# Gate preparation of an attention kernel in whole operations of 1152 columns, from the third slot on

### What does this kernel compute?

```python
mag = np.sqrt(a_re * a_re + a_im * a_im)
scale = np.minimum(mag, 0.999) / (mag + 1e-06)
a_re_n, a_im_n = (a_re * scale, a_im * scale)
for t in range(S):                      # B, H, S, D = 4, 8, 768, 48
    ar, ai = (a_re_n[:, :, t, :, None], a_im_n[:, :, t, :, None])
    new_re = ar * S_re - ai * S_im
    new_im = ar * S_im + ai * S_re
    kv = np.einsum('bhd,bhe->bhde', k[:, :, t], v[:, :, t])
    S_re, S_im = (new_re + kv, new_im)
    y[:, :, t] = np.einsum('bhd,bhde->bhe', q[:, :, t], S_re)
```

### Which lines change?

A helper `piece(w, i)` says what the i-th piece of preparation w covers. For w of 0 and 1 nothing changes. For every later one, pieces 0 and 1 are empty, and piece 2 covers all 1152 columns and raises the semaphores by as much as three parts did. The calls stay where they are in each engine's order, so the whole operation stands where the third part stood. `spread` needs fewer scratch areas and is put into six operations for all columns, and the count of linked operations in a turn of the loop is the constant `TURN`.

```diff
+        def piece(w, i):
+            if isinstance(w, int) and w < 2:
+                return PARTS[i], 1, i
+            return (slice(0, DC), GRP, GRP - 1) if i == GRP - 1 else (None, 0, 0)
...
             def squares2(w, par, i):
-                x = PARTS[i]
+                x, k, i = piece(w, i)
+                if x is None:
+                    return
                 act.wait_ge(s["prodd"], GRP * w + i + 1)
-                act.activation(gre[:, par, x], tp[:, 0, x], ACT.Square).then_inc(s["sq2"], 1)
-                act.activation(gim[:, par, 0, x], tp[:, 1, x], ACT.Square).then_inc(s["sq2"], 1)
+                act.activation(gre[:, par, x], tp[:, 0, x], ACT.Square).then_inc(s["sq2"], k)
+                act.activation(gim[:, par, 0, x], tp[:, 1, x], ACT.Square).then_inc(s["sq2"], k)
...
-                def scale(i):
-                    x = PARTS[i]
+                def scale(part):
+                    x, k, i = piece(w, part)
+                    if x is None:
+                        return
                     dve.wait_ge(s["r0"], GRP * w + i + 1)
...
                 def spread(part):
-                    gr, k_, n = 2 * CU, HALF // BLK - 1, BLK - 1
+                    x, parts, _ = piece(w, part)
+                    if x is None:
+                        return
+                    gr, k_, n = 2 * CU * parts, HALF // BLK - 1, BLK - 1
...
-                    for x in range(2):
-                        for c in range(2):
-                            (link if x and c else mark)(dve.tensor_tensor(m[x][c], now[c], was[x], ALU.mult))
-                    mark(dve.tensor_tensor(now[0], m[0][0], m[1][1], ALU.subtract))
-                    link(dve.tensor_tensor(now[1], m[0][1], m[1][0], ALU.add))
-                    dve.nop().then_inc(s["prodd"], 1)
+                    mark(dve.tensor_tensor(m[0], now[0], was[0], ALU.mult))
+                    mark(dve.tensor_tensor(m[1], now[1], was[1], ALU.mult))
+                    link(dve.tensor_tensor(m[2], now[0], was[1], ALU.mult))
+                    link(dve.tensor_tensor(now[0], now[1], was[0], ALU.mult))
+                    link(dve.tensor_tensor(now[1], m[2], now[0], ALU.add))
+                    link(dve.tensor_tensor(now[0], m[0], m[1], ALU.subtract))
+                    dve.nop().then_inc(s["prodd"], parts)
```

More of the change, by code:

```diff
@@ L580, in _ @@
         def _(act):
-            def mark(ins):
-                ins.then_inc(s["av"], 1)
             def after(w, n):
@@ L589, in squares @@
             def squares(w, par, i):
-                x = PARTS[i]
-                if i == 0:
+                x, k, i = piece(w, i)
+                if x is None:
+                    return
+                if k == GRP or i == 0:
                     act.wait_ge(s["ld_gate"][par], 32 * (w - par) + 64)
@@ L597, in squares @@
                     act.wait_ge(s["k_made"], 2 * GRP * (w - 1) + 2 * i + 2)
-                act.activation(tp[:, 0, x], gre[:, par, x], ACT.Square).then_inc(s["sq1"], 1)
-                act.activation(tp[:, 1, x], gim[:, par, 1, x], ACT.Square).then_inc(s["sq1"], 1)
+                act.activation(tp[:, 0, x], gre[:, par, x], ACT.Square).then_inc(s["sq1"], k)
+                act.activation(tp[:, 1, x], gim[:, par, 1, x], ACT.Square).then_inc(s["sq1"], k)
             def root(w, par, i):
-                x = PARTS[i]
@@ L604, in root @@
-                if i == 0 and (not isinstance(w, int) or w >= 2):
+                x, k, i = piece(w, i)
+                if x is None:
+                    return
+                if (k == GRP or i == 0) and (not isinstance(w, int) or w >= 2):
                     act.wait_ge(s["y_ready"], CU * (w - 1))
                 act.wait_ge(s["mag2"], GRP * w + i + 1)
-                mark(act.activation(tp[:, 1, x], tp[:, 0, x], ACT.Ln))
-                after(w, 2 * i + 1)
-                mark(act.activation(tp[:, 1, x], tp[:, 1, x], ACT.Exp, scale=-0.5))
@@ L610, in root @@
-                after(w, 2 * i + 2)
-                act.activation(gim[:, par, 0, x], tp[:, 1, x], ACT.Square).then_inc(s["y0"], 1)
+                act.activation(tp[:, 1, x], tp[:, 0, x], ACT.Ln).then_inc(s["av"], k)
+                after(w, 2 * i + 1 if k == 1 else GRP)
+                act.activation(tp[:, 1, x], tp[:, 1, x], ACT.Exp, scale=-0.5).then_inc(s["av"], k)
+                after(w, 2 * i + 2 if k == 1 else 2 * GRP)
+                act.activation(gim[:, par, 0, x], tp[:, 1, x], ACT.Square).then_inc(s["y0"], k)
@@ L613, in inverse @@
             def inverse(w, par, i):
-                x = PARTS[i]
+                x, k, i = piece(w, i)
+                if x is None:
+                    return
                 act.wait_ge(s["mag"], GRP * w + i + 1)
-                mark(act.activation(gim[:, par, 0, x], tp[:, 0, x], ACT.Ln, bias=con[:, C_EPS:C_EPS + 1]))
+                act.activation(gim[:, par, 0, x], tp[:, 0, x], ACT.Ln, bias=con[:, C_EPS:C_EPS + 1]).then_inc(s["av"], k)
                 after(w, 2 * GRP + 1 + i)
-                act.activation(gim[:, par, 0, x], gim[:, par, 0, x], ACT.Exp, scale=-1.0).then_inc(s["r0"], 1)
+                act.activation(gim[:, par, 0, x], gim[:, par, 0, x], ACT.Exp, scale=-1.0).then_inc(s["r0"], k)
@@ L628, in inverse2 @@
+                act.activation(gim[:, par, 0, x], tp[:, 1, x], ACT.Square).then_inc(s["sq2"], k)
             def inverse2(w, par, i):
-                x = PARTS[i]
+                x, k, i = piece(w, i)
+                if x is None:
+                    return
                 act.wait_ge(s["norm2"], GRP * w + i + 1)
-                mark(act.activation(gim[:, par, 0, x], gre[:, par, x], ACT.Ln))
+                act.activation(gim[:, par, 0, x], gre[:, par, x], ACT.Ln).then_inc(s["av"], k)
                 after(w, 3 * GRP + 1 + i)
-                act.activation(gim[:, par, 0, x], gim[:, par, 0, x], ACT.Exp, scale=-1.0).then_inc(s["nr0"], 1)
+                act.activation(gim[:, par, 0, x], gim[:, par, 0, x], ACT.Exp, scale=-1.0).then_inc(s["nr0"], k)
@@ L827, in _ @@
             count, base = [0], [0]
+            TURN = 158
             def mark(ins):
@@ L851, in magnitude, with newton @@
                 def magnitude():
[L852 to L859, removed]
+                    for part in range(GRP):
+                        x, k, i = piece(w, part)
+                        if x is not None:
+                            dve.wait_ge(s["sq1"], 2 * GRP * w + 2 * i + 2)
+                            dve.scalar_tensor_tensor(t0[:, x], t0[:, x], 1e-18, t1[:, x], ALU.max, ALU.add)\
+                               .then_inc(s["mag2"], k)
+                def newton(part):
+                    x, k, i = piece(w, part)
+                    if x is None:
+                        return
                     dve.wait_ge(s["y0"], GRP * w + i + 1)
@@ L862, in newton @@
                     link(dve.scalar_tensor_tensor(t1[:, x], g1[:, x], 1.5, t1[:, x], ALU.add, ALU.mult))
-                    dve.tensor_tensor(t0[:, x], t0[:, x], t1[:, x], ALU.mult).then_inc(s["mag"], 1)
-                def scale(i):
-                    x = PARTS[i]
+                    dve.tensor_tensor(t0[:, x], t0[:, x], t1[:, x], ALU.mult).then_inc(s["mag"], k)
+                def scale(part):
+                    x, k, i = piece(w, part)
+                    if x is None:
+                        return
                     dve.wait_ge(s["r0"], GRP * w + i + 1)
@@ L930, in spread @@
                 def spread(part):
-                    gr, k_, n = 2 * CU, HALF // BLK - 1, BLK - 1
+                    x, parts, _ = piece(w, part)
+                    if x is None:
+                        return
+                    gr, k_, n = 2 * CU * parts, HALF // BLK - 1, BLK - 1
                     size = gr * k_ * n
[L935 to L940, removed]
+                    first_ = x.start
+                    m = [g[:, first_:first_ + size].rearrange("p (g k i) -> p g k i", k=k_, i=n) for g in (g2, g1, g0)]
+                    rows_ = slice(first_ // HALF, first_ // HALF + gr)
                     now = [t5[:, c, rows_, 1:, 0:n] for c in range(2)]
                     was = [t5[:, c, rows_, :-1, n:n + 1].to_broadcast([P, gr, k_, n]) for c in range(2)]
-                    for x in range(2):
-                        for c in range(2):
-                            (link if x and c else mark)(dve.tensor_tensor(m[x][c], now[c], was[x], ALU.mult))
-                    mark(dve.tensor_tensor(now[0], m[0][0], m[1][1], ALU.subtract))
-                    link(dve.tensor_tensor(now[1], m[0][1], m[1][0], ALU.add))
-                    dve.nop().then_inc(s["prodd"], 1)
+                    mark(dve.tensor_tensor(m[0], now[0], was[0], ALU.mult))
[5 more added lines that the diff above has]
+                    dve.nop().then_inc(s["prodd"], parts)
                 def carry():
@@ L979, in norm, with factors @@
                 def norm():
[L980 to L986, removed]
+                    for part in range(GRP):
```

(25 more changed lines are left out.)

### What did one profiled run look like?

How to read it: one execution, slowest core, us unless ns; L and a number is a source line. 1 busy time by engine, 2 the same in 40 slices (tenths; PEclk the granted TensorE clock), 3 DMA queues, 4 the chain that set the end, 5 groups by cost and what they waited for, 6 DMA issues and landing times. The chain is left out here.

```text
span 950.9 us, 18594 instructions
## 1 busy us (share of the span) xinstructions
PE 865.6 (91%) x7070; PEld 728.7 (77%) x7070; DVE 681.6 (72%) x1421; ACT 366.0 (38%) x817; POOL 147.8 (16%) x144
## 2 busy tenths in 40 slices
PE   1998799999999999998999999999999993999997
PEld 0596678777877877787778778777888873999997
DVE  5987798888789887968887797989332004886771
ACT  5762045225413532461254145324122223554551
POOL 1000021112111201210111022011101562001011
PEclk9998799999999999999999999999999996999999
DMA  9927432092036206320821262011126424667540
GB/s 233 251 59 187 98 71 58 18 175 59 28 78 122 68 18 126 91 54 18 175 57 31 66 135 66 18 51 43 51 85 216 150 72 149 227 231 238 182 157 27
DMA packets 82591, 100.76 MB, mean 106 GB/s; under 512 B 33638, under 2 KB 75256, under 8 KB 82496
## 3 DMA queue, kind: packets, MB, share of 16 engines
q1 hardware_dynamic: 66256, 76.29, 31.5%
q10 hardware_dynamic: 13680, 18.68, 7.1%
q0 software_dynamic: 2560, 4.51, 1.3%
HBM read 82.32 MB, written 15.77 MB: 103 GB/s over the span
## 5 line engine op out<-in xcount | busy, mean ns | idle before, releaser
L363 PE MATMUL ps<-s_wo,s_gsb 128*128 128x393 f32 x576 | 206.3, 496 | 0.0
L1228 POOL TENSOR_TENSOR s_gsb<-s_asb,s_bsb 128x384 f32<-128x384 f32 x96 | 105.1, 1095 | 600.1 <-ACT s_bsb L655 600.1
L363 PEld LDWEIGHTS ps<-s_wo,s_gsb 128*128 128x128 f32 x576 | 106.8, 191 | 58.4 <-POOL s_gsb L1228 2.9
L655 ACT COPY s_asb<-ps 128x384 f32<-128x384 f32 x96 | 45.6, 475 | 154.0 <-PE ps L347 152.9
L347 PE MATMUL ps<-s_xh,s_wah 128*128 128x384 f32 x288 | 87.2, 411 | 3.8 <-DVE s_xl L1113 2.7
L347 PE MATMUL ps<-s_xh,s_wbh 128*128 128x384 f32 x288 | 69.2, 349 | 12.3 <-ACT s_bsb L655 12.3
L1106 DVE TENSOR_TENSOR s_att<-ps,con 128x512 f32<-128x512 f32 x48 | 30.9, 686 | 65.7 <-PE ps L396 65.7
L655 ACT COPY s_bsb<-ps 128x384 f32<-128x384 f32 x96 | 45.4, 473 | 81.9 <-PE ps L347 81.8
L347 PEld LDWEIGHTS ps<-s_xh,s_wah 128*128 128x128 f32 x288 | 51.1, 190 | 25.1 <-ACT s_asb L655 3.6
L347 PE MATMUL ps<-s_xl,s_wah 128*128 128x384 f32 x288 | 66.2, 338 | 0.0
L347 PE MATMUL ps<-s_xh,s_wal 128*128 128x384 f32 x288 | 66.2, 338 | 0.0
(11 more groups left out here) (236 smaller groups left out, 1806.7 us busy)
## 6 DMA issues: line engine op xcount, KB each, us to landing
s_wo<-in_w_out ACTq DMA_DIRECT2D x95, 192.0 KB, 2.4
s_tp<-in_w SPq DMA_DIRECT2D x8, 1536.0 KB, 6.5
s_gim<-in_w SPq DMA_DIRECT2D x8, 1536.0 KB, 6.9
s_vt<-in_v_t SPq DMA_DIRECT2D x16, 288.0 KB, 7.0
out_rows<-s_x SPq DMA_DIRECT2D x21, 192.0 KB, 3.3
s_gim<-in_aim_t SPq DMA_DIRECT2D x16, 216.0 KB, 3.4
s_gre<-in_are_t SPq DMA_DIRECT2D x16, 216.0 KB, 4.4
s_qk<-in_k_t SPq DMA_DIRECT2D x16, 216.0 KB, 4.0
```

The costliest lines, as they stand in the source:

```text
L363: mm = pe.matmul(ps[:, DOWN + t, 0:ROW_OUT], gsb[:, n % 2, t * P:(t + 1) * P], wo[:, f % WO_BUFS], start=(f == 0), stop=(f == NF1 - 1))
L655: act.copy((asb, bsb)[x][:, n % 2], ps[:, (UP_A, UP_B)[x], 0:TG]).then_inc(s["ab_copied"], 1)
L1228: pool.tensor_tensor(gsb[:, x % 2], asb[:, x % 2], bsb[:, x % 2], ALU.mult).then_inc(s["g_ready"], 1)
```

### How fast was the old version?

| | |
|---|---|
| median of 3 runs | 954.59 us |
| profiled execution, its own time | 952.77 us |
| its span in the trace | 950.9 us |
| TensorE matmuls busy | 865.6 us (91%) |
| VectorE busy | 681.6 us (72%), 1421 instructions |
| ScalarE busy | 366.0 us (38%), 817 instructions |
| GpSimd busy | 147.8 us (16%) |
| mean granted TensorE clock | 0.976 |

### What was expected?

TensorE was taken to bound the slots, so only its waits count. A net +2.0 us at scores(2), less perhaps 0.3 regained later, gave +1.5 to +1.7 us in each of six slots, 9 to 10 us: 963.5 us, range 955.5 to 969.

### Did it help?

Slower: a run takes 4.0% more time than it did.

The kernel with whole operations takes 992.83 us (median of 4 runs, 991.78 to 994.85) against 954.97 us before: a ratio of 1.0397 with a 95% interval of 1.037 to 1.0424, or 38 us more. That lies far outside the range of the forecast, on the side that it named.

A forecast was written before the change was run, and what follows sets the result against it.

The forecast's parts named there:

- the side that it named: Whole kernel: slower by over 0.5%, chance 0.70.
- a net 2.0 us: Up to low_part(1) and scores(2): 2.3 us later behind masked(1), with scores(1) at most 0.3 us earlier; net +2.0 us.
- The gain that was forecast ahead of scores(1): Before the first low_part: whole newton takes about the place of two parts, so scores(1) starts at most 0.3 us earlier.
- the later wait for ScalarE: Behind scores(2): the 1.25 us wait goes, the next copy stands behind whole spread and squares; perhaps 0.3 us regained after it.
- the other outcome that it named: Later in the slot: shorter spread and norm remove all later ScalarE waits, over 2 us a slot; time 953 us.

The follow-up runs named there:

- only the second half back in parts: Changed kernel with spread, squares2, norm, inverse2 and factors back in three parts; squares, magnitude, root, newton, inverse and scale whole: 994.15 us, ratio 1.0398.
- only the second half whole: Changed kernel with root, newton, inverse and scale back in three parts; squares, magnitude and everything from spread on whole: 971.31 us, ratio 1.0151.

### Why the direction was right and the size wrong

The names in this part: a slot is half a batch, three chunks of tokens, and six slots ran with whole operations. In it TensorE starts the attention of chunk j with the matmuls scores(j). Ahead of scores(2) it waits for low_part(1), an operation of VectorE that makes the low part of the chunk's tokens. VectorE works in program order: masked(1), its product on the scores of chunk 1, then scale and `scaled` of the gate preparation, then added(1), the rest of chunk 1, the small pieces first_gates and pair_products, and low_part(1).

**What bounds the slots.** The forecast said that TensorE bounds them and that only the waits ahead of it count. That held: VectorE lost 38 us of work and the kernel became 38 us slower.

**What an operation costs.** The forecast put 1.35 us on 1152 columns of VectorE. It measured 1.36 us where VectorE did not wait inside the operation for GpSimd, and 2.04 us where GpSimd's product was under way at its start; single parts lose 0.7 us there too (1.25 us in place of 0.56). The Trainium skill, "VectorE: DVE Perf Modes", section "The TRN2 errata — SBUF-src ops pay a fixed extra latency per instruction", says that what VectorE's operations on SBUF take beyond the specification is a fixed amount for each instruction; three parts of 0.56 us, 1.68 together, against one of 1.36 agree.

**The wait for low_part(1).** The forecast said that the whole scale, at the place of its last part, makes scores(2) start 2.3 us later, a net 2.0 us. TensorE's wait there grew from 1.70 to 4.77 us, and the stretch from scores(1) to scores(2) by 18.4 us over six slots, 3.1 us in each. Up to added(1) VectorE was 2.4 us later, where 2.3 were forecast: the scale took 4.85 us in place of 1.76, and 0.7 of this came back, as GpSimd's product now delays the scale and no longer the operation behind it. The other 0.7 us is a tiny copy of first_gates, 0.84 us long in place of 0.17. In the changed kernel it started at 465.58 us, 0.2 us behind the next product of GpSimd. The gain that was forecast ahead of scores(1), 0.3 us in a slot, came: 1.9 us in six slots.

**The step that failed.** The forecast went on: TensorE meets the later wait for ScalarE "at the same distance from scores(2) as before". It met it 36.4 us behind scores(2) in place of 33.1, where the second wait for ScalarE stood in the kernel before:

```profile
478.72 0.79 PE L347 MATMUL ps<-s_xh,s_wbh 128*128 128x384 f32 x3 [0.56 <-ACT s_bsb L655]
```

The forecast took for granted that the matmuls behind the longer wait run as fast as ever. They did not: behind the idle time of 4.8 us the granted clock was 0.50 (1.2 GHz in place of 2.4), and the 46 matmuls from scores(2) to the second transposes took 7.85 us in place of 4.73. Behind the 1.70 us wait of the kernel before, in the same slot, it was 1.00. With 24 unused matmuls put into the idle time, scores(2) started as late as in the changed kernel, the clock behind it was 1.00 in all six slots, and the time fell from 992.8 to 976.3 us. So of the loss of 38 us about 16.5 is the clock that follows the idle time, and most of the rest is the idle time itself (18.4 us between scores(1) and scores(2)). The Trainium skill, "TensorE: Matmul & The Clock Gate", section "HAM oscillation — how this bites in real kernels", tells of matmuls that start cold behind the wait of each turn of a loop and pay for it in every turn. The trace of the changed kernel agrees: the clock fell behind this wait in each of the six slots, at a price of 3.1 us in the one looked at.

**The main cause.** The slowdown comes from three whole operations of the scale, 4.85 us of VectorE's time, that stand between masked(1) and low_part(1), where one part of 1.76 us stood. TensorE waits for low_part(1), and runs at half clock behind the longer wait. With only root, newton, inverse and scale back in parts the kernel took 971.3 us, and the waits ahead of scores(1) and scores(2) were those of before. That it is the scale among these four rests on VectorE's timeline, as they were not put back one by one. With only the second half back in parts it took 994.2. The length of one operation is not the cause: the scale cut in three at the late place took 1001.6 us. And with every operation whole, but 3.3 us of later work moved behind low_part(1), the wait fell to 1.5 us, the clock behind it was 1.00 in five of the six slots, and the kernel took 953.5 us.

**The later waits.** The forecast expected that the first wait for ScalarE's copies goes, that the next one takes its place, and that no time is lost or much gained by it. 1.25, 0.55 and, in two slots, 0.42 us became one wait of 1.98 to 2.36 us, so the idle time stayed about the same, and the other outcome that it named, that these waits vanish, came in no slot. But the clock fell behind the merged wait too, in four of the six slots (0.50 from 507 to 510 us), which the forecast had not counted. The DMAs that move the last pair of keys and queries were just in time, as it said, but for one slot, where TensorE waited 1.02 us for them.

**The sum.** 9 to 10 us were forecast, 38 measured. The later start of scores(2) was put at 2.3 us a slot and measured 3.1. The stretch behind scores(2) was put at no loss, perhaps 0.3 us gained, and lost 3.4 us a slot (20.6 in six), most of it by the clock, for which the sum had no term.

**What stays open.** Whole operations cost 14 us even where low_part(1) is early (953.5 against 939.2 us with the same order in parts), and the second half (with squares and magnitude) cost 14 us against the kernel before. In the first pair 8.0 us are again the wait ahead of scores(2), which the kernel in parts then has in no slot. The granted clock says where much of the rest lies. One minus the clock, times the length, added up over windows of 4 us of the six slots, is an estimate of the time lost by it. It gives 3 us in the kernel before, 31 in the changed one, 12 with only the second half whole, 10 with everything whole and low_part(1) early, and 0 with parts and low_part(1) early. It is too high: between the changed kernel and the one with the idle time filled it gives 22 us, and 16.5 were measured. So most of what whole operations of the second half cost seems to be half clock behind the merged wait for ScalarE. With only the second half whole another 4 us are late copies at the end of four slots and the one late start of a slot. No run filled the merged wait, so this share is not shown.

### What carries over to other kernels?

When parts are joined, the joined operation can only stand where one of the parts stood. Mark which other engine's next step stands behind that place; time saved at the other places, where the engine waits anyway, doesn't pay for it. Price a longer wait of TensorE as idle time and also as the matmuls behind it at the lower clock; here the two were about the same size, 18.4 and 16.5 us. And move what nobody waits for behind what somebody waits for: moving first_gates and pair_products behind low_part(1) took 16 us off the kernel before.

### What did the runs show of the hardware?

A long operation of VectorE also holds up GpSimd. In the changed kernel the product that started at 455.86 us, 0.1 us behind a VectorE operation of 1.36 us, took 2.10 us; the next one took 1.05. The timeline of GpSimd there:

```profile
455.86 2.10 POOL L1250 TENSOR_TENSOR s_gsb<-s_asb,s_bsb 128x384 f32<-128x384 f32 x1 [8.16 <-ACT s_bsb L667]
465.35 1.05 POOL L1250 TENSOR_TENSOR s_gsb<-s_asb,s_bsb 128x384 f32<-128x384 f32 x1 [7.38 <-ACT s_bsb L667]
```

The product's mean rose from 1095 to 1263 ns. VectorE's next operation, at 457.15 us, then took 2.04 us in place of 1.36: each made the other wait. The Trainium skill, "SBUF — State Buffer", section "SBUF: two separate sides", says that the pair of ports that the two share is held for the whole instruction by whichever of them started first, and that the other waits. The trace agrees. No wait of TensorE for this product grew.

The clock doesn't follow from the length of one wait: in the kernel before it fell to 0.50 behind two of the six waits of 1.6 to 1.7 us (from 360 and from 534 us) and stayed at 1.00 behind the other four. With parts and an early low_part(1) it did not fall once between 160 and 700 us.
